# Attention probabilities turned in 32x32 blocks by VectorE, with the value product in 32x64 fp32 tiles

**Profiler page.** How to read it: one execution, slowest core, us unless ns; L and a number is a source line. 1 busy time by engine, 2 the same in 40 slices (tenths; PEclk the granted TensorE clock), 3 DMA queues, 4 the chain that set the end, 5 groups by cost and what they waited for, 6 DMA issues and landing times.

```text
span 738.0 us, 12540 instructions
## 1 busy us (share of the span) xinstructions
PE 722.5 (98%) x4128; PEld 673.1 (91%) x4128; DVE 428.5 (58%) x810; ACT 429.0 (58%) x813; POOL 363.9 (49%) x307
## 2 busy tenths in 40 slices
PE   7899999999999999999999999999999999999998
PEld 5689898898989888999999999999999999988886
DVE  6988889888888988324418436332441444855100
ACT  7878888888888996354364244735435346705100
POOL 6976748475578994644567000354455444420000
PEclk9999999999999999999999999999999999999999
DMA  5675575564565111110110000011011110401001
GB/s 155 172 204 140 135 169 144 135 164 118 142 158 134 29 44 37 34 54 29 29 51 7 1 1 1 30 31 57 28 28 50 36 29 28 143 1 71 29 29 43
DMA packets 27874, 53.82 MB, mean 73 GB/s; under 512 B 5104, under 2 KB 13120, under 8 KB 27840
## 3 DMA queue, kind: packets, MB, share of 16 engines
q1 hardware_dynamic: 27536, 53.34, 26.9%
q10 hardware_dynamic: 304, 0.07, 0.1%
HBM read 32.57 MB, written 3.19 MB: 48 GB/s over the span
## 4 chain that ended last, share of the span: by engine, by line
PE 59%; DVE 1%; issue 1%; ACT 1%; DVEq 0%; ACTq 0%
PE pair_bank L1431 14%; PE pair_bank L1433 14%; PE pair_bank L1432 14%; PE bank L1431 6%; PE bank L1433 6%; PE bank L1432 6%; DVE h_lo L1231 0%; ACT g_hi L695 0%; DVE x_lo L1077 0%; ACT wp_hi L695 0%; DVE x_sum_lo L1077 0%; DVE h_f L1193 0%; ACT out_sb L695 0%; DVE x_f L1060 0%; DVE x_f L1053 0%
## 5 line engine op out<-in xcount | busy, mean ns | idle before, releaser
L1186 DVE TENSOR_TENSOR u<-bank,u 128x384 f32<-128x384 f32 x80 | 44.4, 556 | 135.7 <-ACT u L695 126.8
L695 ACT ACTIVATE u<-pair_bank 128x384 f32<-128x384 f32 x120 | 58.7, 491 | 108.0 <-PE pair_bank L1433 107.8
L1047 DVE TENSOR_TENSOR pt_lo<-bank,pt_hi 128x384 fp32r<-128x384 f32 x192 | 97.7, 551 | 24.6 <-ACT pt_hi L695 23.7
L735 ACT ACTIVATE prob<-pair_bank,ebias,escale 128x768 f32<-128x768 f32 x96 | 95.9, 999 | 8.3 <-DVE ebias L1024 8.3
L695 ACT ACTIVATE pt_hi<-bank 128x384 fp32r<-128x384 f32 x192 | 83.7, 489 | 25.1 <-PE bank L1336 24.6
L1324 PE MATMUL pair_bank<-mk,sq 128*128 128x384 f32 x384 | 91.4, 360 | 1.1 <-ACT prob L735 1.1
L1013 DVE TENSOR_REDUCE rowmax<-pair_bank 128x1 f32<-128x768 f32 x96 | 90.8, 946 | 2.0 <-PE pair_bank L1324 2.0
L1336 PE MATMUL bank<-ident,prob 128*128 128x128 f32 x576 | 82.0, 276 | 4.9 <-DVE pt_lo L1047 4.5
L1336 PEld LDWEIGHTS bank<-ident,prob 128*128 128x128 f32 x576 | 66.2, 140 | 20.9 <-issue 7.0
L1431 PE MATMUL pair_bank<-y_hi,g_hi 128*128 128x384 f32 x240 | 80.2, 334 | 0.0
L551 POOL TENSOR_TENSOR g_sum<-g_raw,g_raw 128x256 f32<-128x256 f32 x20 | 18.3, 914 | 109.9 <-PE bank L1433 109.9
(11 more groups left out here) (173 smaller groups left out, 1874.2 us busy)
## 6 DMA issues: line engine op xcount, KB each, us to landing
sq<-hl SPq DMA_DIRECT2D x42, 192.0 KB
qk_raw<-in_qk SPq DMA_DIRECT2D x7, 768.0 KB, 6.2
mk<-hl SPq DMA_DIRECT2D x14, 384.0 KB
w_raw<-in_w SPq DMA_DIRECT2D x16, 256.0 KB, 2.9
v_raw<-in_v SPq DMA_DIRECT2D x16, 192.0 KB, 2.8
inverse_all<-inverse_rows SPq DMA_DIRECT2D x16, 192.0 KB, 3.3
wo_raw<-in_wo SPq DMA_DIRECT2D x12, 256.0 KB, 3.8
out<-out_sb SPq DMA_DIRECT2D x12, 256.0 KB, 2.0
```

Of the source, the lines that this page charges most:

```text
L695: return act.activation(dst, src, ACT.Copy)
L735: act.activation(prob[k % 3][:, :].rearrange("p (c n) -> p c n", c=KC), pair_bank[k % 2][:, :, 0:HALF], ACT.Exp, bias=ebias[:, k:k + 1], s ...
L1047: dve.tensor_tensor(pt_lo[(k // UQ) % 2][cut], t_bank[j][:, 0:384].rearrange("p (t n) -> p t n", t=3), pt_hi[(k // UQ) % 2][cut].bitcast(F ...
L1186: dve.tensor_tensor(acc, src, acc, ALU.add).then_inc(done, 1)
```

**Timings so far.**

| | before |
|---|---|
| time, median of 3 (lowest to highest) | 740.59 us (740.54 to 741.0) |
| span of the profiled execution, first to last instruction | 738.0 us |
| PE matmul busy | 722.5 us (98%), 4128 instructions |
| PE weight load busy | 673.1 us (91%) |
| DVE busy | 428.5 us (58%), 810 instructions |
| ACT busy | 429.0 us (58%), 813 instructions |
| POOL busy | 363.9 us (49%) |
| PE busy in 60 to 100, 100 to 140, 140 to 180 us | 39.83, 39.82, 39.88 of 40 us |
| DVE busy in the same stretches | 35.62, 34.81, 35.48 us |
| PE busy in 260 to 300, 400 to 500 us | 38.06 of 40, 100.00 of 100 us |
| granted TensorE clock | 1.00 |

**Reference program.**

```python
q_bits = (einsum('bhsd,dk->bhsk', q, proj) > 0)      # 6 bits; the same for k
mask = q_bucket[:, :, :, None] == k_bucket[:, :, None, :]
scores = where(mask, q @ k.T / sqrt(D), -1e9)        # B, H, S, D = 2, 8, 768, 64
attn = exp(scores - max(scores)); attn /= sum(attn) + 1e-9
x = (attn @ v) as (1536, 512)
x = ((x @ w1) * (x @ w2)) @ w3 @ w_out               # w1, w2: 512x1024, w3: 1024x1024
x = (sigmoid(x @ w_gate) * (x @ w_val)) @ w_out2     # 512x1536, 1536x512
```

**Modification.** VectorE turns each 128x768 block of exponentials in 32x32 blocks, straight from SBUF to SBUF, in fp32. The transposes on TensorE and the split into `pt_hi` and `pt_lo` go. A value product is a matmul of 32 keys by 64 head dimensions with 192 moving columns, in fp32, one for each of four row groups and two heads; the row groups are four residues of 32 queries and write four PSUM banks. Each row group needs all keys, so v is loaded four times, once for each row group, and is not split. The value products of pair p-1 run in the first five steps of pair p, those of the last pair in the first unit of the dense layers. `fill` moves to steps 6 to 10. There are two `prob` buffers instead of three, the loops over pairs are unrolled, and the projection gets a PSUM bank of its own. In the first dense unit the product with T2 runs ahead of that with T3.

```diff
+CHUNKS = ((0, 4), (4, 9), (9, 14), (14, 19), (19, 24))
+EVACUATED = (3, 2, 0, 1)
...
+        turned_p = [at(f"turned_p{n}", [128, QT, SEQ], F32, XLO + (140 + 18 * n) * KB) for n in range(3)]
+        prob = [at(f"prob{j}", [128, SEQ], F32, XLO + off * KB) for j, off in enumerate((197, 32))]
...
# SyncE
+            def load_v(p):
+                at_least(sp, pv_done, 8 * p)
...
+                for hd in range(2):
+                    for i in range(ROWS):
+                        sp.dma_start(v_copies(p)[hd][32 * i:32 * i + 32, :, :, :].rearrange("a g t d -> a g (t d)"),
+                                     v_d[p, hd, :, :, :].rearrange("(g a) t d -> a g (t d)", g=ROWS)).then_inc(
+                                         v_loaded, 16)
...
# ScalarE
-                at_least(act, t_done, 2 * (s - 2))
+                at_least(act, turned, s - 1)
...
-            def transposed_hi(p, k):
...
-                    copy(pt_hi[(k // UQ) % 2][:, 3 * j:3 * j + 3, 128 * (k % UQ):128 * (k % UQ) + 128],
-                         t_bank[j][:, 0:384].rearrange("p (t n) -> p t n", t=3)).then_inc(pt_hi_done, 1)
...
+            def keep_x(p, i):
+                act.wait_ge(pv_done, 8 * (p + 1))
+                copy(by_rows(x_f, p, i), bank[i][:, 0:32 * QT].rearrange("q (t b) -> q t b", b=32)).then_inc(x_kept, 1)
...
+                    if not first and k in (6, 7):
+                        for i in EVACUATED[2 * (k - 6):2 * (k - 6) + 2]:
+                            keep_x(p - 1, i)
...
# VectorE
-            def transposed_lo(p, k):
-                s = STEPS * p + k
-                for j in range(2):
-                    dve.wait_ge(pt_hi_done, 2 * s + j + 1)
...
-                    dve.tensor_tensor(pt_lo[(k // UQ) % 2][cut], t_bank[j][:, 0:384].rearrange("p (t n) -> p t n", t=3),
-                                      pt_hi[(k // UQ) % 2][cut].bitcast(F32), ALU.subtract).then_inc(pt_lo_done, 1)
+            def block_turn(p, k):
+                s, hd = STEPS * p + k, k // QT
+                dve.wait_ge(exp_done, s + 1)
+                if k % QT == 0:
+                    at_least(dve, pv_done, 8 * (p - 1 + hd))
+                dve.transpose(turned_p[(2 * p + hd) % 3][:, k % QT, :], prob[k % 2][:, :]).then_inc(turned, 1)
...
# TensorE
-            def transpose(p, k):
...
-                        mm = pe.transpose(t_bank[j][:, 128 * t:128 * t + 128],
-                                          prob[k % 3][:, 128 * (3 * j + t):128 * (3 * j + t) + 128], ident[:, :])
...
-                for kt in (2 * part, 2 * part + 1):
-                    for moving in (pt_hi, pt_lo):
-                        mm = pe.matmul(pv_bank[:, 0:HALF], v_st[hd][:, kt, :], moving[slot][:, kt, :],
...
+            def values(p, first_block, last_block):
+                if first_block == 0:
+                    pe.wait_ge(turned, STEPS * (p + 1))
+                    pe.wait_ge(v_loaded, 128 * (p + 1))
+                    pe.wait_ge(wp_kept, p + 1)
+                    pe.wait_ge(codes_done, min(p + 3, PAIRS))
+                    at_least(pe, x_kept, 4 * p)
+                for b in range(first_block, last_block):
+                    t, g = b // ROWS, b % ROWS
+                    for hd in range(2):
+                        for i in range(ROWS):
+                            rows = slice(32 * i, 32 * i + 32)
+                            mm = pe.matmul(bank[i][D * hd:D * hd + D, 0:32 * QT], v_copies(p)[hd][rows, g, t, :],
+                                           turned_p[(2 * p + hd) % 3][rows, :, 32 * b:32 * b + 32],
+                                           start=(b == 0), stop=(b == BLOCKS - 1))
+                            if b == BLOCKS - 1:
+                                mm.then_inc(pv_done, 1)
...
+            def fill_tiles(p, k):
+                if p == 0:
+                    return {7: (0,), 8: (1, 2), 9: (3,), 10: (4, 5), 11: (6, 7)}.get(k, ())
+                return {6: (0,), 7: (1, 2), 8: (3, 4), 9: (5, 6), 10: (7,)}.get(k, ())
+            def pair(p):
                 for k in range(STEPS):
...
+                    if p > 0 and k < len(CHUNKS):
+                        values(p - 1, *CHUNKS[k])
...
-            unit(0, 0, x_high, x_low, x_operand, tuple((values, PAIRS - 1, 3, part) for part in range(3)))
+            unit(0, 0, x_high, x_low, x_operand, ((values, PAIRS - 1, 0, BLOCKS),), t2_first=True)
```

More of the change, by code:

```diff
@@ L400, in spread_rows @@
                                      inverses_spread, 16)
[L402 to L408, removed]
+            def pair(p):
+                if p > 0:
                     write_rows(p)
                     spread_rows(p)
[L411 to L417, removed]
+                assemble(0, p + 1)
+                if p + 2 < PAIRS:
+                    load_qk(p + 2)
+                if p == PAIRS - 2:
+                    sp.wait_ge(pv_done, 8 * p)
+                    load_pair(w1_d, 0, 0)
+                if p > 0:
+                    load_v(p)
+                load_w3(p + 1, 0)
+                assemble(1, p + 1)
+                load_w3(p + 1, 1)
             def load_pair(src, tiles, unit):
@@ L438, in _ @@
             sp.wait_ge(second_k, 3)
-            load_qk(1, 0, 1)
+            load_qk(1)
             sp.wait_ge(rows_set[1], 2)
             sp.wait_ge(q_codes_done, 1)
[L442 to L445, removed]
+            assemble_k_codes(1, 0)
+            assemble_q_codes(1, 0)
+            load_w3(0, 1)
             load_wo1(2)
             load_wo1(3)
-            pair(0, first=True)
-            pair(1)
-            with sp.Fori(2, PAIRS - 2) as p:
+            load_v(0)
+            for p in range(PAIRS - 1):
                 pair(p)
-            load_pair(w1_d, 0, 0)
-            pair(PAIRS - 2, last=True)
             write_rows(PAIRS - 1)
             spread_rows(PAIRS - 1)
+            load_v(PAIRS - 1)
             load_pair(w2_d, 0, 1)
@@ L636, in pair, with last_pair @@
-                if ahead:
-                    pair_sums_low(0, 0)
+            def last_pair():
+                w3_split(0, PAIRS - 1)
+                w3_split(1, PAIRS - 1)
+                pool.wait_ge(assembled[0], copied(0, PAIRS - 1))
+                pool.wait_ge(assembled[1], copied(1, PAIRS - 1))
+                pool.wait_ge(x_sums_done, 2)
+                pool.wait_ge(x_done, 2 * (PAIRS - 2))
+                x_sum(T2, T3, B11, ALU.add)
+                pool.wait_ge(x_sums_done, 4)
+                x_sum(T1, B22, T2, ALU.subtract)
+                pair_raw_low(0, 0)
+                attention_scale(PAIRS - 2)
+                pair_sums_low(0, 0)
+                pool.wait_ge(pv_done, 8 * (PAIRS - 1))
+                for side in range(2):
+                    rounded(x_high(B11, side), x_raw(B11, side)).then_inc(x_hi_early, 1)
+                for side in range(2):
+                    pool.wait_ge(x_hi_early, side + 1)
+                    pool.tensor_tensor(x_low(B11, side), x_raw(B11, side), x_high(B11, side).bitcast(F32),
+                                       ALU.subtract).then_inc(x_low_early, 1)
+                pool.wait_ge(s_done, STEPS * PAIRS)
+                for side in range(2):
+                    rounded(x_high(B22, side), x_raw(B22, side)).then_inc(x_hi_early, 1)
+                for side in range(2):
+                    pool.wait_ge(x_hi_early, side + 3)
+                    pool.wait_ge(x_sums_done, side + 5)
+                    pool.tensor_tensor(x_low(B22, side), x_raw(B22, side), x_high(B22, side).bitcast(F32),
+                                       ALU.subtract).then_inc(x_low_early, 1)
@@ L660, in _ @@
             pool.wait_ge(second_k, 3)
-            v_split(0, 0)
-            pair(0, first=True)
-            with pool.Fori(1, PAIRS - 2) as p:
+            for p in range(PAIRS - 1):
                 pair(p)
-            pair(PAIRS - 2, ahead=True)
-            pair(PAIRS - 1, last=True)
+            last_pair()
+            pool.wait_ge(turned, STEPS * PAIRS)
             pair_raw_low(1, 1)
@@ L717, in x_operand_high @@
                     act.wait_ge(wp_done, PAIRS)
-                    act.wait_ge(x_done, 2 * PAIRS - 1 + 2 * side)
+                    act.wait_ge(x_done, 2 * PAIRS + 2)
                 if q == T4:
@@ new lines, in keep_wp, with pair @@
+            def keep_wp(p):
+                act.wait_ge(wp_done, p + 1)
+                copy(wp[:, p, :], fill_bank[:, :]).then_inc(wp_kept, 1)
+            def pair(p):
+                first, last = p == 0, p == PAIRS - 1
+                for k in range(STEPS):
+                    if not first and k in (6, 7):
+                        for i in EVACUATED[2 * (k - 6):2 * (k - 6) + 2]:
+                            keep_x(p - 1, i)
+                    if p == 1 and k == 0:
+                        keep_wp(0)
+                    if not first and k == STEPS - 1:
+                        keep_wp(p)
+                    if k + 1 < STEPS:
+                        exp(p, k + 1)
+                    elif not last:
```

(101 more changed lines are left out.)

315 lines of the change are left out of this document (81 added, 234 removed).

**Outcome.** Run time went up by 6.1%.

The kernel after takes 786.29 us (median of 4, 783.23 to 787.55) against 740.57 us of the kernel before: a ratio of 1.0614, with a 95% interval of 1.0591 to 1.0636. The forecast was 733 us, with a range of 715 to 772.

What follows compares the result with a forecast made beforehand. TensorE was taken to bound the attention pairs before; after, five steps of a pair would be TensorE's and seven VectorE's. 740.6 - 14 (pairs) + 6 (last pair's values) gives 733 us, range 715 to 772.

Steps and rivals of the forecast that it cites:

- TensorE bounds the pairs before: In the eight attention pairs before, TensorE has no idle, at 31.6 us per pair of heads; VectorE is 88% busy.
- The eight tiles of a block of value products run together in 0.35 us: In the value products, two passes of 192 columns cost about 0.35 us a block, priced from the 384-column fp32 projection.
- The strongest way to the other side: Value blocks: two heads' tiles take turns, 0.6 us a block, a pair 6 us more, near 785 us; slower overall 0.37.
- VectorE's turn takes about 0.9 us where two subtractions of 0.55 stood: In the pairs' VectorE steps, the turn of 768 columns takes about 0.9 us, replacing two 0.55 us subtractions; step 2.3 us.
- The last pair's value products give about 6 us back behind the last exponential: After the last exponential, the last pair's values, 8.5 us, stand almost whole, a quarter before: about 6 us lost.
- Five steps of a pair belong to TensorE and the other seven to VectorE, 29.9 us a pair: In each pair, 5 x 2.55 + 7 x 2.3 + 1 = 29.9 us, 1.7 less, some 14 us over eight.

**Why the prediction was wrong.**

The change made the kernel 6% slower (740.57 to 786.29 us; 733 us was forecast) because it put the loading of v into a loop that sets the length of a pair of heads. TensorE's 128 rows are used as four groups of 32, and each group needs all of v, so 1.5 MB instead of 384 KB is loaded a pair, by eight issues instead of two. Besides, the second half of w3, a weight whose tiles are worked on between the attention steps, is now loaded last in SyncE's queue, behind v, while GpSimd still splits it before it splits the next pair's q and k. Its load landed in 8.6 us instead of 2.9: while v is loaded the DMA share is 1.0 to 1.1. The loop through landings, GpSimd and SyncE takes 39.1 us a pair, where TensorE had taken 32.0. The kernel after with three quarters of v left unloaded, but with all value products and issues, took 760.0 us; with GpSimd splitting q and k ahead of w3, and nothing else changed, 769.4 us; with both, 734.9 us. So these two edits give back 51.4 us, more than the 45.7 lost.

Point by point:

- *TensorE bounds the pairs before.* This held: it had no idle time, at 32.0 us a pair.
- *The eight tiles of a block of value products run together in 0.35 us.* Right: five blocks take 1.81 us, 0.36 each. The strongest way to the other side that was named, the two heads' tiles taking turns at 0.6 us a block, gave 785 us. That it is close to the measured time is chance: at full clock no full step of value products shows it, and the blocks of 0.7 us (2.87 us for four) stand where the granted clock was 0.50, after waits for v. The Trainium skill, page "TensorEngine Tiling (Array Packing)", section "Key Properties", says that different tiles can load weights and multiply in parallel; the trace agrees, with 0.36 us a block.
- *VectorE's turn takes about 0.9 us where two subtractions of 0.55 stood.* Nearly: 0.97 us.
- *The last pair's value products give about 6 us back behind the last exponential.* Near: the stretch behind it grew by 5.5 us. Within it the products themselves took 9.5 us, where 8.5 were forecast.
- *Five steps of a pair belong to TensorE and the other seven to VectorE, 29.9 us a pair.* This is the step that failed. It asked only which of the two compute engines ends last, and left out the queue of SyncE, GpSimd's order and the landing of transfers, all three put at nothing without a reason. The measured pair was 39.1 us, and its chain of waits ran through no TensorE and no VectorE instruction. From 100 to 250 us VectorE's row maximum idled 39.3 us waiting for scores. The sum was right for the engines that it had: with v's bytes cut to a quarter and q and k split first, a pair took 30.8 us. With nothing left out, q and k split first, v loaded once in five of the pairs and copied to the other row groups by ScalarE and GpSimd, a pair took 29.4 us and the kernel 733.08 us.
- *What could have been seen.* The change has four copies of v behind the issues for q and k, and the full diff moves a load of w3 to the end of a pair's queue. Adding the durations of before along this queue gives a loop: some 7.9 us of splitting and scaling q and k, 2.3 us for w3, 7 us or more for each head's nine transfers, eight issues of v at 0.33 us and a landing of 2.9 us. These make an estimate of some 30 us, as much as the 29.9 that the two compute engines were given. That the landing would grow to 8.8 us no row of before shows.

Two other explanations fall. The granted clock was 0.76 to 0.91 in the stretches from 22 to 260 us, but with added transposes on TensorE that brought it to 0.96 to 1.00 from 100 to 180 us the kernel still took 784.3 us. And it is not the 1.5 KB length of v's runs: with 6 KB runs nothing changed (768.4 against 769.4 us). Of the 43.1 us by which the span grew, all but 5.5 arose before the last exponential.

How the 51.4 us divide isn't a plain sum: the two edits alone gave 16.9 and 26.3 us, and 8 us came only with both. With q and k split first alone, the chain of waits still ran through v's landing (9.21 us), and with a quarter of the bytes alone through w3, GpSimd and SyncE. Moving only the issues of v to ScalarE, with q and k split first, gave 13.0 us; moving only the second load of w3 forward gave 10.7 us. These overlap and aren't to be added. What the number of v's issues costs apart from its bytes wasn't shown alone: the one kernel with fewer issues, two of 768 KB, landed its bytes far later.

**What to carry to other kernels.**

When a change takes work off the engine that bounds a stage, list the next bounds with the issuing queue and the transfers among them: follow one iteration around, from request to landing to the engine that prepares the data to the queue that requests again, and add it up. A layout that multiplies an operand's copies is paid for here in the landing of every transfer queued behind them; copying within SBUF by engines that idle was cheaper here than loading again (737.6 and 733.1 us against 756.5 with four loads). A stage's low clock can be a sign of waits: filling TensorE's idle time with added work told which here, since the clock rose and the time stayed (784.3 against 786.3 us).

**What the runs showed that had not been expected.**

- Two issues of 768 KB with a leading broadcast over four row groups, in place of eight of 192 KB, made the kernel 100 us slower (768.4 to 868.1 us), though SyncE spent 2.5 us less a pair on issuing them.
- GpSimd copied 32x1536 fp32 values in 1.46 us, 0.95 ns a column, as fast as ScalarE (1.49 us), while its additions and subtractions over 128x384 took 0.83 and 1.01 us, 2.2 ns and more a column.
- A small transfer landed later behind many bytes: with 1.5 MB of v a pair ahead of them, SyncE waited up to 8.7 us for four writes of 1.5 KB, and in the kernel before up to 2.4 us.
